# Hidden tiles of two expert layers kept in PSUM until their rest is made, and the decay scan one slot forward

**Profile.** The page is one execution under the profiler, slowest core; times in us unless marked ns, Lnnn a source line. Parts: engine busy times, 40 slices in busy tenths (PEclk is TensorE's granted clock), DMA queues, the critical chain, the costliest instruction groups (busy, mean ns, idle before and its releaser), DMA issues.

```text
span 1072.6 us, 27828 instructions
## 1 busy us (share of the span) xinstructions
PE 1034.4 (96%) x11056; PEld 889.9 (83%) x11056; DVE 636.6 (59%) x999; ACT 414.7 (39%) x783; POOL 547.9 (51%) x1573
## 2 busy tenths in 40 slices
PE   6998989999899999999999999999999999999998
PEld 5776768878688888898888988888898888898897
DVE  7776366677765566666556657547657546342333
ACT  3452443454443334343334434234334235332332
POOL 4777755728546356575365585374585373500000
PEclk9998999999999999999999999999999999999999
DMA  9964576666967665758646648646648743556552
GB/s 175 188 140 90 136 148 201 178 167 186 265 167 195 156 150 134 172 142 209 156 128 156 156 134 217 157 122 161 146 143 207 162 125 113 158 163 228 165 172 74
DMA packets 268544, 172.73 MB, mean 161 GB/s; under 512 B 200832, under 2 KB 230528, under 8 KB 268416
## 3 DMA queue, kind: packets, MB, share of 16 engines
q1 hardware_dynamic: 268416, 170.96, 61.9%
HBM read 144.18 MB, written 26.74 MB: 159 GB/s over the span
## 4 chain that ended last, share of the span: by engine, by line
PE 75%; DVE 5%; issue 2%; ACT 2%; SPq 1%; DMA 1%; DVEq 0%; ACTq 0%
PE aside L862 30%; PE moe_bank L930 13%; PE moe_bank L915 9%; PE both L825 3%; PE both L725 3%; PE both L763 2%; PE both L835 2%; PE both L839 2%; PE both L755 2%; PE both L806 2%; DVE bkT L1422 1%; PE both L814 1%; PE both L738 1%; PE both L788 1%; PE both L848 1%
## 5 line engine op out<-in xcount | busy, mean ns | idle before, releaser
L666 POOL TENSOR_TENSOR inv_tmp<-blk,inv 128x60 f32<-128x60 f32 (+24 forms) x744 | 248.0, 333 | 316.0 <-DVE blk L1443 259.0
L670 POOL TENSOR_TENSOR inv<-inv,inv_tmp 128x60 f32<-128x60 f32 (+24 forms) x744 | 258.9, 348 | 58.3
L930 PE MATMUL moe_bank<-v_ring,h_hi 128*128 128x320 f32 x768 | 176.7, 317 | 0.0
L1523 DVE TENSOR_TENSOR hidden<-left 128x512 f32<-128x512 f32 x96 | 68.4, 713 | 128.1 <-ACT left L1230 128.1
L862 PE MATMUL aside<-xT_hi,w_ring 128*128 128x512 f32 x480 | 132.2, 405 | 0.5 <-ACT xT_hi L1237 0.5
L930 PEld LDWEIGHTS moe_bank<-v_ring,h_hi 128*128 128x128 f32 x768 | 129.2, 190 | 3.8
L862 PE MATMUL aside<-x2T_hi,w_ring 128*128 128x512 f32 x480 | 132.1, 405 | 0.0
L1511 DVE TENSOR_TENSOR h_lo<-hidden,h_hi 128x512 fp32r<-128x512 f32 x144 | 100.7, 700 | 49.3 <-ACT h_hi L1218 47.8
L1218 ACT CAST h_hi<-hidden 128x512 fp32r<-128x512 f32 x144 | 89.4, 621 | 98.8 <-DVE hidden L1523 55.0
L930 PE MATMUL moe_bank<-v_ring,h_lo 128*128 128x320 f32 x384 | 119.4, 311 | 0.0
L1230 ACT ACTIVATE left<-aside 128x512 f32<-128x512 f32 x96 | 57.3, 597 | 110.0 <-PE aside L862 83.8
(11 more groups left out here) (146 smaller groups left out, 1598.1 us busy)
## 6 DMA issues: line engine op xcount, KB each, us to landing
w_ring<-gate_rows SPq DMA_DIRECT2D x40, 640.0 KB, 4.5
w_ring<-win_rows SPq DMA_DIRECT2D x40, 640.0 KB, 4.0
v_ring<-wout_rows SPq DMA_DIRECT2D x80, 320.0 KB, 2.9
v_ring<-fold_rows SPq DMA_DIRECT2D x48, 384.0 KB, 4.2
gate_rows<-w_ring SPq DMA_DIRECT2D x8, 640.0 KB, 4.5
win_rows<-w_ring SPq DMA_DIRECT2D x8, 640.0 KB, 4.3
wout_rows<-v_ring SPq DMA_DIRECT2D x16, 320.0 KB, 4.7
stage<-in_moe_w SPq DMA_DIRECT2D x8, 512.0 KB
```

What stands on the lines that cost most here:

```text
L666: nc.gpsimd.tensor_tensor(tmp, x[:, j, 0:j].unsqueeze(2).broadcast_to([P, j, X - lo]), mine[:, j:j + 1, lo:X].broadcast_to([P, j, X - lo]) ...
L670: nc.gpsimd.tensor_tensor(mine[:, 0:j, lo:X], mine[:, 0:j, lo:X], tmp, ALU.add).then_inc(solve, 1)
L930: last = nc.tensor.matmul(bank(f"o{s}")[:, 0:M], h[at % RING][:, s * P:(s + 1) * P], weights[:, rest * M:(rest + 1) * M], start=f == 0 and ...
L1523: nc.vector.tensor_tensor(hidden[x % 2][:], left[x % 2][:], left[x % 2][:], ALU.mult).then_inc(squared, 1)
```

**Old kernel.**

| | before |
|---|---|
| median of 3 executions | 1076.54 us (1075.65 to 1079.66) |
| profiled execution, time / span | 1074.58 / 1072.6 us |
| TensorE busy | 1034.4 us, 96% |
| VectorE busy | 636.6 us, 59% |
| ScalarE busy | 414.7 us, 39% |
| GpSimd busy | 547.9 us, 51% |
| take (relu) L1230, mean of one | 597 ns |
| combine of the second layer L1523 | 713 ns |
| round L1218 | 621 ns |
| rest L1511 | 700 ns |
| TensorE busy, 400 to 500 us | 99.23 of 100 us |
| TensorE busy, 200 to 300 us | 92.64 of 100 us |

**Computes.**

```python
for t in range(S):
    y[:, :, t] = einsum('bhd,bhde->bhe', rt, state)
    Sa = einsum('bhde,bhe->bhd', state, at)
    state = state * wt[:, :, None, :] - outer(Sa, bt) + outer(vt, kt)
...
h1 = ((x @ w1) * (x @ w2)) @ w3 @ w_out          # 320 -> 1024 -> 320
h  = maximum(h1 @ w_in, 0.0)                     # 320 -> 2048
out = h * h @ w_out2                             # 2048 -> 320
```

**Patch.** The product of `combine` is written over its own PSUM bank, and ScalarE's rounding and VectorE's rest read it there. A bank with such a tile is free for TensorE when its rest is made: for `b` that of the tile before, for `c` that of the tile two before, which had the same bank. Bank 0 of the first layer is still free after `take`. For the second layer `combine` is now max(bank, 0) times the relu'd copy, one instruction as before. The tile `hidden` stays in the program for the opening only. Counts of tiles taken, combined and rested take the place of the drained counts of banks 0 and 1. In the attention `turn_w` of window n + 2 comes ahead of `make_x1` instead of ahead of `make_u1`, `scan` right behind `add_x1`, and the second half of `invert_decay` one slot behind the first instead of last in the window.

```diff
--- before.py
+++ after.py
@@ -203,8 +203,8 @@
         w_loaded = [sem(f"w_loaded{x}") for x in range(SLOTS)]
         v_loaded = [sem(f"v_loaded{x}") for x in range(SLOTS)]
         x_loaded, x_rounded, x_split = sem("x_loaded"), sem("x_rounded"), sem("x_split")
-        squared, hi_made, lo_made, h_used, out_stored = (
-            sem("squared"), sem("hi_made"), sem("lo_made"), sem("h_used"), sem("out_stored"))
+        taken, combined, hi_made, lo_made, h_used, out_stored = (
+            sem("taken"), sem("combined"), sem("hi_made"), sem("lo_made"), sem("h_used"), sem("out_stored"))
 
         def wait(eng, s, value):
             if value > 0:
@@ -269,11 +269,12 @@
             x, o, per = PLACE[use]
             wait(eng, drained[x], 2 * per * i + 2 * o)
 
-        def wait_made(eng, x, i):
-            if x < FT:
-                wait_drained(eng, f"b{x}", i)
-            else:
-                wait(eng, squared, FT2 * i + x - FT + 1)
+
+        def hidden_at(x):
+            return bank(f"b{x}" if x < FT else f"c{x - FT}")
+
+        def tile_of(x, i):
+            return (FT + FT2) * i + x
 
         def fill(ins, use):
             ins.then_inc(filled[PLACE[use][0]], 1)
@@ -875,6 +876,23 @@
                     loads = at // SLOTS + 1 - (FT2 // SLOTS if at >= V_FIRST else 0)
                     pe.wait_ge(v_loaded[at % SLOTS], 16 * loads)
 
+            def wait_left(x, i):
+
+                if x:
+                    pe.wait_ge(taken, tile_of(x, i))
+                else:
+                    wait(pe, lo_made, tile_of(0, i) - 1)
+
+            def wait_right(x, i):
+                wait(pe, lo_made, tile_of(x, i))
+
+            def wait_hidden(x, i):
+
+                if x == 0:
+                    pe.wait_ge(taken, tile_of(FT, i))
+                else:
+                    pe.wait_ge(lo_made, tile_of(FT + x - 1, i))
+
             def turn_w3(ft):
                 pe.wait_ge(staged[stage_of(ft)], staged_count[ft])
                 for part in range(PARTS):
@@ -957,7 +975,7 @@
                             at = (FT + FT2 // 2) * i + f
                             wait_w(at)
                             for n, use in enumerate((f"a{f}", f"b{f}")):
-                                wait_bank(pe, use, i)
+                                (wait_left, wait_right)[n](f, i)
                                 into_hidden(use, w_ring[at % SLOTS], 5 * P * n, xT_hi, xT_lo,
                                             *((wait_x,) if use == "a0" else ()))
                                 yield
@@ -968,7 +986,7 @@
                         if f < FT2:
                             at = (FT + FT2 // 2) * i + FT + f // 2
                             wait_w(at)
-                            wait_bank(pe, f"c{f}", i)
+                            wait_hidden(f, i)
                             into_hidden(f"c{f}", w_ring[at % SLOTS], 5 * P * (f % 2), x2T_hi, x2T_lo,
                                         *((wait_x2,) if f == 0 else ()))
                             yield
@@ -1103,10 +1121,10 @@
                 if one:
                     turn_rows(n + 1)
                 next(beside)
-                make_x1(n)
-                next(beside)
                 if two:
                     turn_w(n + 2)
+                make_x1(n)
+                next(beside)
                 make_u1(n)
                 next(beside)
                 turn_uv(n)
@@ -1210,24 +1228,20 @@
                     nc.scalar.copy(split_w(at)[0], staged_w(x)).then_inc(w_rounded, 1)
 
             def round_hidden(x, i):
-                at = (FT + FT2) * i + x
-                wait_made(act, x, i)
+                at = tile_of(x, i)
+                act.wait_ge(combined, at + 1)
                 if at < RING:
                     act.wait_ge(fold_stored[at], 64 * 2)
                 wait(act, h_used, at + 1 - RING)
-                nc.scalar.copy(h_hi[at % RING][:], hidden[x % 2][:]).then_inc(hi_made, 1)
+                nc.scalar.copy(h_hi[at % RING][:], hidden_at(x)).then_inc(hi_made, 1)
 
             def take(x, i):
-                use = f"a{x}" if x < FT else f"c{x - FT}"
-                wait_filled(act, use, i)
-                if x >= 2:
-                    wait_made(act, x - 2, i)
-                elif i:
-                    wait_made(act, FT + FT2 + x - 2, i - 1)
+                wait_filled(act, f"a{x}" if x < FT else f"c{x - FT}", i)
+                wait(act, combined, tile_of(x, i) - 1)
                 if x < FT:
-                    drain(nc.scalar.copy(left[x % 2][:], bank(use)), use)
+                    nc.scalar.copy(left[x % 2][:], bank(f"a{x}")).then_inc(taken, 1)
                 else:
-                    drain(nc.scalar.activation(left[x % 2][:], bank(use), ACT.Relu), use)
+                    nc.scalar.activation(left[x % 2][:], hidden_at(x), ACT.Relu).then_inc(taken, 1)
 
             def round_x(i):
                 act.wait_ge(x_loaded, 128 * (i + 1))
@@ -1506,22 +1520,20 @@
                                             ALU.subtract).then_inc(w_split, 1)
 
             def rest_hidden(x, i):
-                at = (FT + FT2) * i + x
+                at = tile_of(x, i)
                 dve.wait_ge(hi_made, at + 1)
-                nc.vector.tensor_tensor(h_lo[at % RING][:], hidden[x % 2][:], h_hi[at % RING][:].bitcast(F32),
+                nc.vector.tensor_tensor(h_lo[at % RING][:], hidden_at(x), h_hi[at % RING][:].bitcast(F32),
                                         ALU.subtract).then_inc(lo_made, 1)
 
             def combine(x, i):
-                wait(dve, lo_made, (FT + FT2) * i + x - 1)
+                into = hidden_at(x)
+                dve.wait_ge(taken, tile_of(x, i) + 1)
                 if x < FT:
-                    wait_drained(dve, f"a{x}", i)
                     wait_filled(dve, f"b{x}", i)
-                    drain(nc.vector.tensor_tensor(hidden[x % 2][:], left[x % 2][:], bank(f"b{x}"), ALU.mult),
-                          f"b{x}")
+                    nc.vector.tensor_tensor(into, left[x % 2][:], into, ALU.mult).then_inc(combined, 1)
                 else:
-                    wait_drained(dve, f"c{x - FT}", i)
-                    nc.vector.tensor_tensor(hidden[x % 2][:], left[x % 2][:], left[x % 2][:],
-                                            ALU.mult).then_inc(squared, 1)
+                    nc.vector.scalar_tensor_tensor(out=into, in0=into, scalar=0.0, in1=left[x % 2][:],
+                                                   op0=ALU.max, op1=ALU.mult).then_inc(combined, 1)
 
             def rest_x(i):
                 for k in range(3):
@@ -1681,14 +1692,15 @@
                     invert_decay(n + 2, 0)
                 next(beside)
                 if two:
+                    invert_decay(n + 2, 1)
+                next(beside)
+                if two:
                     new_state(n)
                 next(beside)
                 mask_read(n)
                 next(beside)
                 scale_y(n)
                 next(beside)
-                if two:
-                    invert_decay(n + 2, 1)
                 next(beside)
             for _ in beside:
                 pass
```

More of the change, by code:

```diff
@@ L1105, in _ @@
                 next(beside)
+                if two:
+                    turn_w(n + 2)
                 make_x1(n)
                 next(beside)
-                if two:
-                    turn_w(n + 2)
                 make_u1(n)
```

**After the run.** Run time stayed within half a per cent, down by 0.41%.

The changed kernel takes 1072.06 us in the median (1067.63 to 1074.85) against 1076.53 us: the ratio is 0.9959, with a 95% interval of 0.9945 to 0.9972, so 4.4 us or 0.41% faster. In the kernel after, `both<-azk,bkT` is line 726, `into_hidden` 863, the relu product 1535, the rest 1525.

The account below looks back on a forecast made before the run. TensorE was taken to bound the kernel, busy 1034 of 1072.6 us. Waits removed, -3.8 us, and held banks, +3.5 us, made about nothing: 1076 us, range 1070 to 1081 us.

Parts of the forecast that it names:

- multiplying in PSUM instead of SBUF saves TensorE nothing: For the relu product, rounding and rest on the tiles: having them in PSUM was claimed to gain TensorE nothing.
- 1.3 of the 3.5 us of the wait for the scan: At TensorE's long wait for a scan after 230 us: the earlier scan takes back 1.3 of 3.5 us.
- 2.5 us of the waits for bkT: At TensorE's other waits, chiefly for bkT (6.9 us in all): the new order takes back about 2.5 us.
- 3.8 us together: Whole gain claimed in the attention, from the waits for the scan and the others: -3.8 us.
- 0.4 us a tile where the second layer begins: At the third relu tile, whose bank still holds the first: TensorE waits 0.4 us a tile, partly taken back behind it.
- 0.6 us a tile where the first begins: At a tile's start, third right-hand product: the second rest, behind the first reciprocal, ends some 0.6 us too late.
- 1.5 us in the last tile: Last tile, without attention: a chain of four steps outlasts the 2.1 us product covering it, costing about 1.5 us.
- 3.5 us net: Whole cost of the held banks: +4.5 us less the 1 us that earlier waits swallow, so +3.5 us.
- The rival of 1083 us: Held banks stop TensorE beyond tile starts, about 1.5 us in each of six tiles: 1083 us; slower given 0.14.

**Why the prediction was nearly right in the time and wrong about half of its cause.**

The forecast was 1076 us, range 1070 to 1081, most likely within 0.5%. Measured were 1072.06 us, ratio 0.9959 (0.9945 to 0.9972): inside both, but 3.9 us under the number, and clearly faster where about nothing was forecast.

**The main cause.** Two things gained and one cost: 3.5 us came from a shorter wait for bkT in the last 16 of the 24 windows and about 3.6 us from the windows ahead of them, where the wait for the scan lies, and the end of the kernel behind them (the tail), with the last tile, lost 2.7 us. The gain of 3.5 us and the loss are shown; the 3.6 us are what is left of the 4.4 us, and their cause is in part argued.

TensorE's `cross` (the product behind the scaled keys bkT) waited in three windows of four for bkT, at the end of a queue on VectorE: relu product, transpose, rest, bkT. The change shortens that queue twice. It takes a reciprocal of 1.74 us from ahead of it, and it shortens its steps, from the start of ScalarE's relu to that of bkT, from 2.93 us to 2.63 us (2.58 us with the tiles in PSUM alone) by letting VectorE read its bank of PSUM and wait for one semaphore instead of two. With the order alone changed the kernel took 1068.87 us (ratio 0.9945), with the tiles in PSUM alone 1072.89 us (0.9972). Over the 16 windows from 300 to 945 us (the stretch) the first took 2.6 us off, the second 3.3, the full change 3.5: one wait was there to take, and either half takes most of it. In a window where `cross` started 2.93 us after `turn_bk` (TensorE's transposes of the keys) before, it starts 2.63 us after it with either half and with both, and bkT is ready by then. The wait goes in pieces: from `turn_bk` to `make_u0` the four windows of a tile took 8.70, 8.51, 8.51 and 8.49 us before and 8.59, 8.19, 8.12 and 8.49 us after, too little for a large row in the list of waits.

**The step that failed: "multiplying in PSUM instead of SBUF saves TensorE nothing".** It was argued from TensorE's side, which does not read the tile. But the product, rounding and rest stand in the queues on whose end TensorE waits. Keeping the tiles in PSUM alone made the kernel 3.0 us faster, although it also adds all the held banks. Taking only the PSUM operand into the relu product, with the tile still in SBUF, brought 2.8 of the 3.3 us in the stretch and cost nothing in the tail. Putting only the second wait back lost 0.6 of the 3.3 us.

**What the order brings.** The forecast took back 1.3 of the 3.5 us of the wait for the scan and 2.5 us of the waits for bkT, 3.8 us together. The order alone brought 5.9 us (3.9 to 8.1 by its interval). The 2.5 us is near the 2.6 us that it took off the 16 windows, though the forecast read 1.4 us of waits for bkT "after 230 us" from a row that ends at 300 us; from there on another 2.1 us is listed. The 1.3 us was read rightly. Before, ScalarE's split of a late weight tile started at 290.58 us and `turn_uv` at 293.30 us, since VectorE's scan stood behind the same split. After, the same two are at 291.28 and 292.71 us: the scan had been done at 289.3 us, and only ScalarE's own copy is left in between. That is 2.72 us against 1.43 us. In all ten traces it is 2.59 to 2.85 us with the scan in its old place and 1.42 or 1.43 us with the scan forward. The idle time in the list also depends on when that tile lands, so it is no measure by itself. With the tiles in PSUM, the forward scan without the moved reciprocal took 1072.17 us, the moved reciprocal without the forward scan 1073.82 us, where the change took 1072.06 us: once the queue is shorter, the reciprocal's place has little left to bring, 0.6 us of the 16 windows.

What the forecast left out is the clock behind that wait. In the nine traces where TensorE had been idle for 2.45 us or more ahead of `turn_uv`, the granted clock of the 10 us (290 to 300 us, or 280 to 290) in which `turn_uv` starts was 0.82 to 0.87, and from `turn_uv` to `make_read` it took 7.65 to 8.58 us (7.85 in the kernel before). Only in that of the full change, idle for 1.43 us, did the clock stay at 1.00, and it took 6.37 us. So in these two executions the wait of the kernel before cost 1.5 us more than its idle time. These are single executions, and the two other kernels with the scan forward also had the fall, behind 2.45 and 3.33 us, since the late tile landed later there.

**What the held banks cost.** Forecast were 0.4 us a tile where the second layer begins, 0.6 us a tile where the first begins, and 1.5 us in the last tile, 3.5 us net. Where the second layer begins, the product waits 0.17 us, in four tiles alike. These two rows from the timeline after show it, with the idle time and what ended it in brackets.

```profile
397.63 1.40 PE L863 MATMUL aside<-x2T_hi,w_ring 128*128 128x512 f32 x5 [0.17 <-DVE h_lo L1525]
...
560.79 1.40 PE L863 MATMUL aside<-x2T_hi,w_ring 128*128 128x512 f32 x5 [0.17 <-DVE h_lo L1525]
```

It is less than the 0.4 us forecast: that the shorter queue brings the rest earlier is likely, as with the second wait put back it is 0.24 us. Where the first layer begins there is no listed wait in the four middle tiles. The forecast had added a reciprocal of 1.74 us ahead of the rest, but left out that it takes the place of the scan (1.55 us), which went ahead of the product; the 0.19 us between them fits into the 0.56 us that VectorE had been idle there. In the kernel after, the rest ends at 496.96 us and the product starts at 497.02, 0.86 us after the `turn_uv` ahead of it instead of 0.79 us before: a cost of 0.07 us where 0.6 us was forecast. (The rows before give 0.27 us between the end of that rest and the start of the product, not the 0.2 us that the forecast read.) In the first tile, where VectorE also splits weights, the two waits are 0.70 and 0.26 us.

**The term that was too small: the last tile.** Forecast were 1.5 us: a chain of four steps on ScalarE and VectorE, 2.63 us together, against a product of 2.1 us that covers it. But 2.1 us is what the two records of such a product add up to, and they overlap the next one; in the kernel before, one starts every 1.81 us. Against that the chain is 0.82 us too long, an estimate of 2.5 us for three waits:

```profile
968.90 1.30 PE L862 MATMUL aside<-xT_hi,w_ring 128*128 128x512 f32 x5
970.03 0.84 PE L862 MATMUL aside<-xT_lo,w_ring 128*128 128x512 f32 x3
970.71 1.30 PE L862 MATMUL aside<-xT_hi,w_ring 128*128 128x512 f32 x5
```

In the kernel after nothing lies between the products, and three of them wait:

```profile
965.72 1.43 PE L863 MATMUL aside<-xT_hi,w_ring 128*128 128x512 f32 x5 [0.39 <-DVE h_lo L1525]
...
970.04 1.45 PE L863 MATMUL aside<-xT_hi,w_ring 128*128 128x512 f32 x5 [0.38 <-DVE h_lo L1525]
...
1011.41 1.39 PE L863 MATMUL aside<-x2T_hi,w_ring 128*128 128x512 f32 x5 [1.02 <-DVE h_lo L1525]
```

The listed idle time is 1.8 us, near the 1.5 us argued, but the tail, from `make_read` of the last window on, lost 2.7 us. From the start of the left-hand product ahead of the first of these rows (963.36 us) to that row it is 2.36 us instead of 1.81, and from there to the next product 1.96, so a listed 0.39 us costs 0.7. At 1011.41 us the listed 1.02 us costs 1.3 (3.02 us instead of 1.84, and 0.1 behind it). Products without a gap overlap at their ends, and a wait loses that overlap too. All six kernels that held the banks have a tail of 126.4 to 126.5 us. All four that did not have 123.7 us.

**The sum.** The change: 3.5 us off the stretch of 16 windows, 2.7 us onto the tail, and 4.4 us by the ratio, which leaves 3.6 us to the head, the part before 300 us. By the same count the order alone leaves 3.3 us to it and the tiles in PSUM alone 2.4 us. These last three are good to about 2 us, as the clock falls there by chance: in one profiled execution it was 0.71 over 10 us behind an idle time of 2.62 us, in another 1.00 behind the same one. Another wait of the head differs too: ahead of the `cross` at about 230 us TensorE was idle for 1.86 us in the kernel before and with the order alone, and the clock fell behind it (0.85 and 0.83 over 10 us), but for 1.14 to 1.17 us in the six kernels with the tiles in PSUM, and there it stayed at 1.00 (as it did behind 1.74 us with only the product's operand in PSUM). So both halves can gain in the head, by their waits and by the clock behind them; that the scan carries the gain of the full change is argued more than shown. The rival of 1083 us, stops in all six tiles, did not come: its own terms, six times 1.5 us less 3.8 us, would give about 1082 us.

**What stays open.** Of the 0.35 us by which the tiles in PSUM alone shortened the queue, 0.14 us went with GpSimd's work cut short and 0.07 us is the second wait. About another 0.1 us is that bkT started 0.04 us after the end of the rest before and 0.08 us ahead of it after. That also came with the operand in PSUM alone, where the rest's own operands were the same, and no run tells why.

**What to carry to other kernels.**

When an engine bounds the kernel and waits a little in each period for the end of another engine's queue, look at every step of that queue, also at those whose result the bounding engine does not read. A gap of 0.3 us can hide behind overlapping records, so compare the distance of two marks and not only the list of waits. Two changes that shorten the same queue don't add up: here 2.6 and 3.3 us made 3.5, as TensorE's own work ahead of `cross` ends the wait once the queue is short enough. An idle time can also cost more than its length, by the clock that falls behind it. A place held longer costs where nothing else covers it, such as a last tile without the work beside it: the product that reads the bank but writes to SBUF had nearly the whole gain of the stretch without that cost.

**What the runs showed of the hardware.**

- VectorE and GpSimd slowed each other. With the relu product reading one operand from PSUM GpSimd's busy time fell from 547.9 to 518.0 us, with the rest doing so too to 484.7 us, for the same 1573 instructions; with the order alone changed it was 545.4 us. With GpSimd's operands cut to one element the relu product took 690 instead of 720 ns from 320 to 940 us. The Trainium skill, SBUF — State Buffer, Who interferes with whom, says that a VectorE instruction with both inputs in SBUF contends with a GpSimd instruction that reads SBUF, and that one with at most one SBUF input, outside the 2-port modes, does not. These runs agree: the longest relu product took 852 ns before and 700 ns after.
- ScalarE's rounding of 128 x 512 elements took 621 ns from SBUF and 588 ns from PSUM, also in the last tile, where GpSimd does nothing.
- With the tiles in PSUM, a second wait on VectorE that was long satisfied moved the product from 0.63 to 0.70 us after the start of ScalarE's relu of 0.60 us, also in the last tile, where GpSimd does nothing.
- Behind an idle time of 2.45 us or more ahead of `turn_uv` TensorE's granted clock fell to 0.82 to 0.87 over 10 us in nine traces; behind 1.43 us it stayed at 1.00 in one. Behind 2.62 us at about 148 us it was 1.00, 0.83, 0.71 or 0.66.
